# Probabilities times v in plain fp32 by two column halves, and separate buffers for the first gathered rows

**Profile.** One profiled execution on the slowest core, in us unless ns is written; L12 is line 12 of the kernel. 1 busy time (PEld: TensorE's weight loads), 2 busy tenths in 40 slices (PEclk: granted clock), 3 DMA queues, 4 the chain that ended last, 5 costly groups with the idle time before them and its releaser, 6 DMA issues.

```text
span 1022.8 us, 17645 instructions
## 1 busy us (share of the span) xinstructions
PE 926.6 (91%) x5042; PEld 785.2 (77%) x5043; DVE 480.6 (47%) x910; ACT 395.1 (39%) x884; POOL 529.9 (52%) x658
## 2 busy tenths in 40 slices
PE   4899999999998179999999999999189999999997
PEld 3888888888887058888888888887168887887886
DVE  3798988998998732222222222221443323332222
ACT  1687887887887212222222222221012222222221
POOL 5466666666667576888965564767691100000000
PEclk9999999999999679999999999999589999999999
DMA  7423223223231515877742424335331001001001
GB/s 154 78 40 65 46 46 65 46 43 68 46 145 44 182 53 195 288 248 267 252 179 90 166 94 154 128 118 186 93 123 42 24 18 62 21 1 42 1 1 41
DMA packets 101901, 101.12 MB, mean 99 GB/s; under 512 B 69664, under 2 KB 69664, under 8 KB 101344
## 3 DMA queue, kind: packets, MB, share of 16 engines
q1 hardware_dynamic: 90112, 72.74, 23.8%
q0 software_dynamic: 4400, 14.42, 4.5%
q10 hardware_dynamic: 7344, 13.37, 3.6%
HBM read 78.24 MB, written 22.28 MB: 98 GB/s over the span
## 4 chain that ended last, share of the span: by engine, by line
PE 61%; DVE 6%; issue 2%; DMA 1%; ACT 1%; POOL 0%; DVEq 0%; ACTq 0%; POOLq 0%
PE h_ps L1185 5%; PE h_ps L1187 5%; PE y_ps L1232 5%; PE y_ps L1234 5%; PE h_ps L1186 5%; PE y_ps L1233 5%; PE d_ps L1285 4%; PE d_ps L1287 4%; PE d_ps L1286 4%; PE g_ps L1261 4%; PE g_ps L1262 4%; PE g_ps L1263 4%; PE ht_ps L1217 2%; PE xgt_ps L1175 1%; DVE one_max L802 1%
## 5 line engine op out<-in xcount | busy, mean ns | idle before, releaser
L532 POOL TENSOR_TENSOR w<-w_raw,w 128x1024 fp32r<-128x1024 f32 x80 | 191.3, 2392 | 6.7
L976 DVE TENSOR_TENSOR ht_lo<-ht_ps,ht_hi 128x512 fp32r<-128x512 f32 x56 | 36.1, 687 | 243.4 <-ACT ht_hi L737 243.4
L431 POOL TENSOR_SCALAR w<-w_raw 128x1024 fp32r<-128x1024 f32 x80 | 85.9, 1074 | 85.8 <-PE y_ps L1234 70.9
L648 ACT ACTIVATE probs<-sc_ps,stats 128x768 f32<-128x768 f32 x96 | 95.5, 995 | 18.0 <-DVE stats L804 16.5
L828 DVE TENSOR_TENSOR pt_lo<-pt_ps,pt_hi 128x384 fp32r<-128x384 f32 x192 | 97.9, 549 | 3.3 <-ACT pt_hi L657 3.0
L802 DVE TENSOR_REDUCE one_max<-sc_ps 128x1 f32<-128x768 f32 x96 | 91.9, 957 | 14.9 <-PE sc_ps L1077 12.6
L1077 PE MATMUL sc_ps<-k,q 128*128 128x384 f32 x384 | 87.5, 351 | 10.6 <-POOL k L431 7.7
L746 ACT ACTIVATE y_sb<-y_ps 128x512 f32<-128x512 f32 x28 | 16.8, 599 | 198.8 <-PE y_ps L1234 198.8
L657 ACT ACTIVATE pt_hi<-pt_ps 128x384 fp32r<-128x384 f32 x192 | 84.7, 492 | 16.2 <-PE pt_ps L1088 15.5
L1185 PE MATMUL h_ps<-w,xt_hi 128*128 x224 | 90.8, 405 | 0.1
L1232 PE MATMUL y_ps<-w,ht_hi 128*128 x224 | 87.9, 393 | 2.3 <-DVE ht_lo L976 2.3
(11 more groups left out here) (165 smaller groups left out, 2105.1 us busy)
## 6 DMA issues: line engine op xcount, KB each, us to landing
w_raw<-in_moe_w SPq DMA_DIRECT2D x32, 1024.0 KB, 5.1
y_slots<-y_sb ACTq DMA_DIRECT2D x28, 256.0 KB, 2.0
x_slots<-x_sb SPq DMA_DIRECT2D x26, 256.0 KB, 2.3
q_in<-in_q SPq DMA_DIRECT2D x32, 192.0 KB, 3.1
k_in<-in_k SPq DMA_DIRECT2D x32, 192.0 KB, 3.8
xg<-x_slots ACTq DMA_DIRECT2D x23, 256.0 KB, 3.4
w_raw<-in_moe_w_in SPq DMA_DIRECT2D x4, 1024.0 KB, 4.9
w_raw<-in_moe_w_out SPq DMA_DIRECT2D x4, 1024.0 KB, 5.0
```

What stands on the lines that cost most here:

```text
L532: G.tensor_tensor(lo, src, hi.bitcast(F32), ALU.subtract).then_inc(w_sem, 1)
```

**Timings so far.**

| | before |
|---|---|
| median of 3 runs | 1021.13 us (1019.46 to 1022.82) |
| the profiled execution, and its span | 1024.59 us, span 1022.8 us |
| TensorE busy over the span | 926.6 us (91%) |
| busy from 20 to 365 us (attention): TensorE, VectorE, ScalarE, GpSimd | 295.50, 298.16, 247.19, 219.31 us of 345 |
| granted TensorE clock from 20 to 365 us, as a share of full speed | 0.96 |
| busy from 740 to 760 us (start of the dense layer): TensorE | 15.62 of 20 us, clock 0.71 |

**Computes.**

```python
# attention: batch 2, heads 8, seq 768, head_dim 64
mask = q_bucket[:, :, :, None] == k_bucket[:, :, None, :]
scores = scale * np.matmul(q, k.transpose(0, 1, 3, 2))
scores = np.where(mask, scores, -1000000000.0)
scores = scores - np.max(scores, axis=-1, keepdims=True)
attn = np.exp(scores)
attn = attn / (np.sum(attn, axis=-1, keepdims=True) + 1e-09)
return np.matmul(attn, v).astype(np.float32)
...
# experts: 1536 tokens of 512, w1 512x1024, w2 1024x512
h = np.maximum(x[mask] @ w1[e], 0.0)
out[mask] += top2_w[mask, k, None] * (h @ w2[e])
...
# dense: w_in 512x2048, w_out 2048x512
h = x @ w_in
g = h - np.tanh(h)
return (g @ w_out).astype(np.float32)
```

**Modification.** The split of v and of the turned probabilities is gone. The turned probabilities are copied as they are in fp32, those of the first three key chunks by ScalarE and those of the last three by VectorE. TensorE multiplies `v_in` (64 columns, plain fp32) by them in six products for a pair: the first three chunks are summed on output partitions 0 to 63, the last three on 64 to 127, in turns, and the later product adds the halves as before. The load of v waits on the product that last read its buffer, with a semaphore of its own. At the dense layer's entry, the rows of the third and fourth tile are gathered into `o_out`, which is idle then; the four gathers wait for nothing between them, and GpSimd waits for the four combinations before it goes on splitting weights.

```diff
@@ -124,16 +124,14 @@
             q_in = sb(a, "q_in", [P, 2, NT, 2, D])
             k_in = sb(a, "k_in", [P, 2, NT, 2, D])
             v_in = sb(a, "v_in", [P, 2, NT, D])
+            turned_p = sb(a, "turned_p", [P, 2, NT, PAIR])
             q1 = sb(a, "q1", [P, 2, S], F32R)
             q2 = sb(a, "q2", [P, 2, S], F32R)
             k1 = sb(a, "k1", [P, 2, S], F32R)
             k2 = sb(a, "k2", [P, 2, S], F32R)
-            v12 = sb(a, "v12", [P, 2, NT, 2 * D], F32R)
             raw = sb(a, "raw", [P, 2, PAIR])
             kbits = sb(a, "kbits", [P, PAIR])
             probs = sb(a, "probs", [P, 2, S])
-            pt_hi = sb(a, "pt_hi", [P, 2, 2, NT // 2, PAIR], F32R)
-            pt_lo = sb(a, "pt_lo", [P, 2, 2, NT // 2, PAIR], F32R)
             one_max = sb(a, "one_max", [P, 2, 2])
             stats = sb(a, "stats", [P, 2, 2])
             rowsum = sb(a, "rowsum", [P, 2 * NT])
...
@@ -303,6 +302,9 @@
             cols = slice(0, BANK) if j is None else slice(j * P, (j + 1) * P)
             return a[:, :, :, cols].rearrange("p o c q -> p (o c) q")
 
+        def first_got(t):
+            return y_got if t < GROUP // 2 else o_out
+
         def tile_after(f):
 
             return f // 3 - 1 if f % 3 == 0 and 0 < f // 3 <= GROUP else None
...
@@ -354,15 +356,21 @@
 
                 if not (isinstance(it, int) and it == 0):
                     sp.wait_ge(turned, NT * (h - 1))
-                    sp.wait_ge(v_sem, h - 1)
                 for dst, src in ((q_in, q_v), (k_in, k_v)):
                     for c in range(2):
                         sp.dma_start(dst[:, u, :, c, :], src[bass.ds(h, 1)].rearrange("o p i d -> (o p) i d")).then_inc(
                             first_q if dst is q_in and isinstance(h, int) and h == 0 else head_in[u], 16)
-                sp.dma_start(v_in[:, u, :, :], v_v[bass.ds(h, 1)].rearrange("o p i d -> (o p) i d")).then_inc(head_in[u], 16)
+
+            def load_v(it, u):
+                h = 2 * it + u
+                if not (isinstance(it, int) and it == 0):
+                    sp.wait_ge(pv_sem, NT // 2 * (h - 1))
+                sp.dma_start(v_in[:, u, :, :], v_v[bass.ds(h, 1)].rearrange("o p i d -> (o p) i d")).then_inc(v_loaded[u], 16)
 
             load_head(0, 0)
             load_head(0, 1)
+            load_v(0, 0)
+            load_v(0, 1)
 
             with nc.allow_non_contiguous_dma(reason="small gate inputs"):
                 for half in range(2):
...
@@ -374,9 +382,15 @@
             sp.wait_ge(zero_sem, 1)
             for t in range(2 * N // P, SLOT_TILES):
                 sp.dma_start(rows(ys_v, t), x_sb[:, TT - 1, :]).then_inc(zero_fill, 16)
-            with sp.Fori(1, ITERS) as it:
+            load_head(1, 0)
+            load_head(1, 1)
+            with sp.Fori(2, ITERS) as it:
                 load_head(it, 0)
+                load_v(it - 1, 0)
                 load_head(it, 1)
+                load_v(it - 1, 1)
+            load_v(ITERS - 1, 0)
+            load_v(ITERS - 1, 1)
 
             def load_piece(n):
 
...
@@ -511,14 +525,6 @@
                 copy(k2[D:P, par, cols], kbits[D:P, :], PENALTY).then_inc(kfix_sem, 1)
                 pool.wait_ge(kfix_sem, 2 * n + 2)
 
-            def split_v(par, h, it):
-                pool.wait_ge(head_in[par], loaded(par, it))
-                if not (isinstance(h, int) and h < 2):
-                    pool.wait_ge(pv_sem, 3 * (h - 1))
-                copy(v12[:, par, :, 0:D], v_in[:, par]).then_inc(v_hi_sem, 1)
-                pool.wait_ge(v_hi_sem, h + 1)
-                G.tensor_tensor(v12[:, par, :, D:P], v_in[:, par], v12[:, par, :, 0:D].bitcast(F32), ALU.subtract).then_inc(v_sem, 1)
-
             def split_piece(blk, c, half):
 
                 n = 4 * blk + c
...
@@ -612,16 +612,19 @@
                     stage_x(*gathered_after(blk, 1))
 
             def gather(t):
-                after(pool, x2_sem, t - 1)
+                dst, landed = (first_got(t), got_first[t]) if t < GROUP else (y_got, got[t % 2])
+                if t >= GROUP:
+                    pool.wait_ge(x2_sem, t - 1)
                 for c in range(2):
-                    pool.indirect_dma_start(out=y_got[:, 2 * (t % 2) + c, :], out_offset=None, in_=y_slots[:, :],
-                                            in_offset=bass.IndirectOffsetOnAxis(ap=slot_u[:, c, t:t + 1], axis=0)).then_inc(got[t % 2], 16)
+                    pool.indirect_dma_start(out=dst[:, 2 * (t % 2) + c, :], out_offset=None, in_=y_slots[:, :],
+                                            in_offset=bass.IndirectOffsetOnAxis(ap=slot_u[:, c, t:t + 1], axis=0)).then_inc(landed, 16)
 
             end = pool.value_load(ends_i[0:1, E - 1:E], min_val=E, max_val=SLOT_TILES)
             pool.wait_ge(y_out, 16 * end)
             pool.sem_inc(copy_due, 1)
             for t in range(GROUP):
                 gather(t)
+            pool.wait_ge(x2_sem, GROUP)
             for c in range(4):
                 for half in range(2):
                     split_piece(E + 1, c, half)
...
@@ -648,14 +651,13 @@
                 A.activation(probs[:, c, :], sc_ps[:, c, :, 0:HALF], ACT.Exp, bias=stats[:, c, 1:2],
                              scale=stats[:, c, 0:1], accum_out=rowsum[:, r % 12:r % 12 + 1]).then_inc(exp_sem, 1)
 
-            def pt_hi_part(g, r, it):
+            def copy_first_keys(g, r, it):
                 c, w = r % 2, r // 2 % 2
-                for j in range(2):
-                    act.wait_ge(pt_sem, 2 * g + j + 1)
-                    if j == 0 and not (isinstance(g, int) and g < 4):
-                        act.wait_ge(pv_sem, 6 * it + r // 2 - 1)
-                    A.activation(pt_hi[:, w, j, :, c * P:(c + 1) * P],
-                                 pt_ps[:, j, 0:HALF].rearrange("p (k q) -> p k q", q=P), ACT.Copy).then_inc(pt_hi_sem, 1)
+                act.wait_ge(pt_sem, 2 * g + 1)
+                if not (isinstance(g, int) and g < 4):
+                    act.wait_ge(pv_sem, 6 * it + r // 2 - 1)
+                A.activation(turned_p[:, w, 0:NT // 2, c * P:(c + 1) * P],
+                             pt_ps[:, 0, 0:HALF].rearrange("p (k q) -> p k q", q=P), ACT.Copy).then_inc(pt_copied[0], 1)
 
             def o_copy(w):
                 act.wait_ge(pv_sem, w + 1)
...
@@ -821,12 +823,13 @@
                     after(dve, kfix_sem, 2 * (3 * h + p - 3))
                     V.tensor_scalar(kbits[D:P, :], prep_ps[D:P, PAIR:], 0.0, k_off[D:P, 0:1], ALU.is_gt, ALU.subtract).then_inc(kbits_sem, 1)
 
-            def pt_lo_part(g, r):
+            def copy_last_keys(g, r, it):
                 c, w = r % 2, r // 2 % 2
-                for j in range(2):
-                    dve.wait_ge(pt_hi_sem, 2 * g + j + 1)
-                    V.tensor_tensor(pt_lo[:, w, j, :, c * P:(c + 1) * P], pt_ps[:, j, 0:HALF].rearrange("p (k q) -> p k q", q=P),
-                                    pt_hi[:, w, j, :, c * P:(c + 1) * P].bitcast(F32), ALU.subtract).then_inc(pt_lo_sem, 1)
+                dve.wait_ge(pt_sem, 2 * g + 2)
+                if not (isinstance(g, int) and g < 4):
+                    dve.wait_ge(pv_sem, 6 * it + r // 2 - 1)
+                V.tensor_copy(turned_p[:, w, NT // 2:NT, c * P:(c + 1) * P],
+                              pt_ps[:, 1, 0:HALF].rearrange("p (k q) -> p k q", q=P)).then_inc(pt_copied[1], 1)
 
             def row_sums(w, col):
 
...
@@ -986,11 +989,16 @@
             def combine(gr, j):
 
                 t = GROUP * gr + j
-                dve.wait_ge(got[j % 2], 32 * (GROUP // 2 * gr + j // 2 + 1))
+                src = y_got
+                if isinstance(gr, int) and gr == 0:
+                    src = first_got(j)
+                    dve.wait_ge(got_first[j], 32)
+                else:
+                    dve.wait_ge(got[j % 2], 32 * (GROUP // 2 * gr + j // 2 - 1))
                 after(dve, x2t_sem, t - 1)
-                V.tensor_scalar(x2[:, j % 2, :], y_got[:, 2 * (j % 2), :], gate_w[:, 0, bass.ds(t, 1)], None, ALU.mult).then_inc(first_sem, 1)
+                V.tensor_scalar(x2[:, j % 2, :], src[:, 2 * (j % 2), :], gate_w[:, 0, bass.ds(t, 1)], None, ALU.mult).then_inc(first_sem, 1)
                 dve.wait_ge(first_sem, t + 1)
-                V.scalar_tensor_tensor(x2[:, j % 2, :], y_got[:, 2 * (j % 2) + 1, :], gate_w[:, 1, bass.ds(t, 1)], x2[:, j % 2, :], ALU.mult, ALU.add).then_inc(x2_sem, 1)
+                V.scalar_tensor_tensor(x2[:, j % 2, :], src[:, 2 * (j % 2) + 1, :], gate_w[:, 1, bass.ds(t, 1)], x2[:, j % 2, :], ALU.mult, ALU.add).then_inc(x2_sem, 1)
 
             def x2_lo(gr, j):
                 dve.wait_ge(x2hi_sem, GROUP * gr + j + 1)
...
@@ -1082,20 +1090,21 @@
                 c = r % 2
                 pe.wait_ge(exp_sem, g + 1)
                 for j in range(2):
-                    after(pe, pt_lo_sem, 2 * g - 1 + j)
+                    after(pe, pt_copied[j], g)
                     for i in range(NT // 2):
                         n = j * NT // 2 + i
```

(32 more changed lines are left out.)

**Estimate beforehand.** VectorE was taken as attention's fullest engine, with TensorE setting the pace after the change. From 1021 us, 21 us less in attention and 6 us less at the dense entry gave 994 us, range 976 to 1037 us.

**After the run.** Run time went down by 1.2%.

The changed kernel took 1009.85 us (median of 4 runs, 1005.73 to 1011.32) where the kernel before took 1020.3 us in the runs beside it (1019.01 to 1022.82). The ratio is 0.9882, with a 95% interval of 0.9861 to 0.9902: 12.0 us faster (10 to 14). The two medians themselves lie 10.5 us apart.

The account below looks back on a forecast made before the run.

Parts of the forecast that it names:

- 6 us at the dense entry: Dense entry: later gathers wait for no combinations, GpSimd splits no weights beside VectorE's combining; first product about 6 us earlier.
- The direction: Whole kernel: the change makes it faster, chance 0.70; within 0.3% 0.04, slower 0.26.
- attention term: Attention stage, about 345 us for 96 query tiles: 0.22 us less per tile, 21 us less in all.
- the column halves run side by side: Attention's product: the two halves use different columns of TensorE's array and run at once; taken as likelier.
- the product then costs the same as before: Attention's product with v: 1.3 to 1.6 us per pair if halves run side by side, against 1.4 us before.
- a tile goes from 3.17 to 2.95 us, 96 times: Attention: each query tile falls from some 3.17 to about 2.95 us, 0.22 us less for each of 96.
- GpSimd's freedom: Attention: GpSimd loses the splitting of v; named without a size.
- The strongest way to the other side: Attention: halves run in sequence, 1.2 to 1.5 us more per pair, attention some 22 us longer, kernel 1037 us; slower 0.26.

Follow-up runs that it names:

- product part alone: The changed kernel with the dense entry's gathers and combining put back as before; 1014.54 us, ratio to the kernel before 0.9938.
- gather part alone: The kernel before with only the separate gather buffers and GpSimd's wait for the four combinations; 1013.27 us, ratio to the kernel before 0.9924.

**Why the prediction was wrong on the size.**

The kernel became 12.0 us faster (10 to 14), where 27 us was forecast: 21 us in attention and 6 us at the dense entry. The direction and the entry were right; the attention term was three to five times too large, as attention gained 4 to 6 us.

**The main cause of the gain.** It has two halves of about equal size. With the product part alone the kernel took 1014.54 us, 6.3 us less than before (4 to 9). With the gather part alone it took 1013.27 us, 7.8 us less (5 to 10). The product part gains because one copy a tile on each of VectorE and ScalarE replaces two and GpSimd no longer splits v, and is held small by the passages into and out of the column halves; the gather part gains because the dense layer's first product comes sooner after the last expert output.

**That the column halves run side by side: right.** In the changed kernel the two halves' instructions start 0.006 to 0.007 us apart and the pairs of them 0.216 us apart, twelve instructions in six rounds. With the halves queued one after the other the product of a pair rose from 1.61 to 2.10 us and the kernel to 1029.61 us. "TensorEngine Tiling (Array Packing)" of the Trainium skill says under Key Properties that different tiles can load weights and multiply in parallel; the trace agrees, with those 0.006 to 0.007 us.

**That the product then costs the same as before: wrong.** It was put at 1.3 to 1.6 us, "as before". Before it was 1.40 us, after 1.61 us: six rounds 0.216 us apart make 1.3 us, which leaves some 0.3 us for the passages in and out. TensorE's load stream shows them as idle time, 0.17 us ahead of the product and 0.39 us behind it (the last round still streams in part of that), in 42 to 46 of the 48 pairs. With the one product cut into two parts by full-width products, no instruction added, the kernel took 9.5 us more. So the passage between full width and halves stands on the path. The same section of that page says that a change of tiling mode drains TensorE; the trace agrees, with the 0.17 and 0.39 us.

**That a tile goes from 3.17 to 2.95 us, 96 times: this is the step that failed.** In the steady loop a tile went from 3.18 to 3.15 us (a twelfth of the sums below). VectorE was taken for the fullest engine (298.16 us against TensorE's 295.50, from 20 to 365 us), and its relief was credited to every tile; the 2.95 us itself came from no row. In the steady stretch from 100 to 300 us TensorE was the fuller one before the change, 189.53 us of 200 against VectorE's 179.39. That left 10.5 us of TensorE's time idle, some 15 us over the whole of attention (an estimate: times 293.4 over 200), so 21 us were not there to gain unless TensorE's own work became less, and the column halves made it more. The waits of TensorE's loads that the profile lays to VectorE's low parts were 5.3 us in 14 places before, in all of attention. What the lighter VectorE and ScalarE work is worth was measured with the full-width product kept: first to last product 284.0 us, against 293.4 and 295.2 us in two traces with the attention code of before. That is 9 to 11 us, half of the 21 us; 9 us is the fairer figure, as the kernel with 295.2 us had a spell of the lower clock ahead of its last product. The periods say why:

| | six periods in the steady loop, us | sum |
|---|---|---|
| before | 6.92, 6.52, 5.99, 6.89, 5.79, 6.04 | 38.15 |
| lighter VectorE and ScalarE work, product at full width | 6.92, 6.16, 5.77, 6.91, 5.61, 5.75 | 37.12 |
| changed kernel | 7.14, 5.82, 5.99, 7.06, 5.82, 5.96 | 37.79 |

Two of six, at the turn of a head, stayed at 6.9 us. There the scores wait for GpSimd to make the new head's rows of k: 7.7 us of TensorE's waits in 12 places, before and after alike. Three others gained 0.18 to 0.29 us and only one 0.36 us, for there was little to gain: summing the gaps in TensorE's load stream over such six periods of the kernel before gives 1.42, 1.26, 0.59, 1.41, 0.42 and 0.74 us idle, and 1.41, 0.80, 0.42, 1.42, 0.24 and 0.38 us with the lighter work. Outside the turns of the heads TensorE was already working back to back for some 5.3 of every 5.8 to 6.5 us, and of what was idle then, a part stands ahead of the turning of q or k, up to 0.39 us at a time before and 0.37 us with the lighter work (the profile lays some of it to VectorE's bits of an earlier step and names no releaser for the rest). The column halves then took back what the relief gave in most of them, and the steady loop's gain came to sit in the second period alone, 6.52 to 5.82 us. That is the one in which GpSimd had split v beside VectorE's work on the path; with the lighter work but v still split it was 6.16 us. So GpSimd's freedom, which the forecast named and gave no term, is worth some 0.55 us every two heads (the 0.34 us and the 0.2 us that the passage costs there as in the other five), about 4 us over attention's eight times two heads: an estimate from these periods, as no run took v's splitting out by itself. The passages then cost 9 to 10 us in all, 0.2 us in each of 48 pairs, as one more passage into and out of the halves did in each pair (9.8 us of attention). In all it was 289.2 us from the first to the last product, so 4 to 6 us gained in place of 9 to 11. Some 2 us of that gain sit in two of the last pairs, where GpSimd is already splitting expert weights: 6.33 and 6.45 us before, 5.30 and 5.27 us after.

**The 6 us at the dense entry: about right.** From the last copy of expert output to the first dense product the time fell from 26.3 to 21.0 us, 5.3 us. In the four other kernels with the old gathers it was 25.4 to 27.5 us, in the two others with the new ones 21.6 and 22.1 us. Which part of the edit did it, the separate buffers or GpSimd's waiting with the weight splitting, was not taken apart.

Another 1.5 us came with the clock: TensorE starts the dense layer at its lower level of 1.2 GHz for a while, and the same 1184 recorded matmuls took 270.09 us of busy time before (granted clock 0.98 of the full 2.4 GHz) and 268.55 us after (0.99). The shorter entry is not what does that. With the product cut in two and the gathers as before, the entry was as long as ever, 27.4 us, and the same matmuls took 268.20 us (0.99); with the gathers alone, and an entry of 22.1 us, they took 269.23 us.

**The strongest way to the other side** was that the halves run one after the other. It did not happen, and even with the halves queued in turn the kernel came to 1030 us (one run) and not to 1037 us. The 2.6 to 2.9 us forecast for that case, twelve instructions at an estimated 0.21 to 0.24 us each, should read 2.5 to 2.9 us; the rounds measured 0.216 us.

**What stays open.** The total times put 3 us between the product with column halves and the one at full width, the traces 5 us, and the intervals hold both. GpSimd's freedom from splitting v was not isolated in a run; its 4 us are read from the periods. Why the passages cost 0.17 and 0.39 us, and why a head's turn keeps its wait for GpSimd, the runs do not say.

**What to carry to other kernels.**

A high busy share of one engine in a pipelined loop is not yet the pace of the loop: compare the shares in the steady stretch alone, list the periods of several turns, see which ones wait for what, and credit the relief only to those. Two column halves give plain fp32 products with 64 weight columns nearly the rate that split fp32r products at full width have (1.61 against 1.40 us a pair), and rid the other engines of the splitting, but each passage into and out of the halves costs (0.2 us a pair here); keep such products together, alternate the halves in the queue, and put no full-width instruction between them. Before comparing traces of two kernels, compare the stretches in which their granted clocks differ. Where a short stage stands idle between two busy ones, an idle buffer for its first loads and keeping another engine's heavy work off the stage's few operations can be worth as much as a rework of the main loop.

**What the runs showed of the hardware.**

- Two matmuls in different column halves, neighbours in the queue, start 0.006 to 0.007 us apart; the next two follow 0.216 us later, 0.267 us in the first step of a product (plain fp32, 256 columns moved, two instructions for each product).
- Going from full width into halves left TensorE's load stream idle for 0.17 us, and going back for 0.38 to 0.39 us, in 46 and 42 of the 48 products; ahead of the second part of a product cut in two it was 0.13 us.
- With the six instructions of one half queued ahead of the six of the other, the twelve starts of one product spread over 1.62 us, against 1.14 us when they alternate, and not over the 2.4 us of eleven steps of 0.216 us. The first matmul of a half is recorded at 430 ns and the others at 379 or 380 ns; the second one of 430 ns starts 0.49 us after the first. It seems that the second half begins before the first is through, but the records don't name the half.
- VectorE's plain copy of 128x384 fp32 from PSUM took 557 ns, no less than the subtraction of the same size that it replaced (550 ns).
- The start of attention's first product moved between 34.6 and 38.6 us from one profiled kernel to another, by 3.3 us between two with the same code ahead of it (38.6 and 35.3 us). It followed the clock: a 128x384 product of the scores took 522 ns until 38.0 us in the one and until 26.5 us in the other, and some 337 ns from then on.
- VectorE's combining of 128x512 took 0.75 us where GpSimd was only gathering, and 2.71 and 2.70 us where GpSimd was splitting weights (its own operations of 2.40 and 2.39 us began 0.24 and 0.23 us earlier). In the same way VectorE's two-column operation ahead of the exponentials took 0.44 to 0.46 us in 10 of 65 cases from 100 to 300 us where GpSimd still split v for ten heads in that time; in the changed kernel, without that splitting, none of 64 took over 0.20 us.
